# Reordering ScalarE's and VectorE's work within a unit, and the sync queue's loads and stores, in a fused attention and two-MLP kernel

## What was changed

In layer two the queue issues the load of x ahead of the store of y, and in layer one a load of v ahead of the store of x. In a unit ScalarE copies u1 first and u3 ahead of `side`, and takes `g_hi` of H11, H22 and H21 in both layers; VectorE takes `g_hi` of H12 in both, gates H21 at the head of the next unit, and adds sum22 ahead of `side`. ELU's Relu and Exp of H12 have `g_hi` of H21 between them. In the front, blocks T4 and X22 of the first segment, `dn_hi(0)` and two weight splits come earlier, one GpSimd wait is dropped, and TensorE does one more product `a_w` ahead of `product1(0)`.

```diff
@@ sync @@
             for s in range(1, NP - 1):
+                next_v(s + 1, 0)
                 store_x(s - 1)
-                next_v(s + 1, 0)
                 next_v(s + 1, 1)
...
             for p in range(NP - 2):
+                load_x(p + 2)
                 store_y(p)
-                load_x(p + 2)
@@ gpsimd @@
-            pool.wait_ge(c_dve, N_INV + 2 * KC)
@@ scalar @@
             nc.scalar.activation(small[:, 1:2], small[:, 1:2], ACT.Exp)
+            w1_hi(2)
+            w1_hi(3)
...
-            w1_hi(2)
             block_hi(0, X11)
+            block_hi(0, X21)
             aw_raw(0)
-            w1_hi(3)
             aw_raw(1)
             up_hi(0, 0)
-            block_hi(0, X21)
+            up_hi(0, 1)
             aw_raw(2)
-            up_hi(0, 1)
+            block_hi(0, T2)
             up_hi(0, 2)
             aw_raw(3)
-            block_hi(0, T2)
             copy_u1(0)
+            block_hi(0, T1)
+            dn_hi(0)
+            block_hi(0, T3)
             aw_raw(4)
-            block_hi(0, T1)
             copy_u2(0)
+            block_hi(0, T4)
             aw_raw(5)
-            block_hi(0, T3)
+            block_hi(0, X22)
+            aw_raw(6)
             copy_u3(0)
-            aw_raw(6)
             aw_raw(7)
-            dn_hi(0)
...
@@ scalar: side @@
-                if u == 0:
+                if u == 0 and s:
                     block_hi(s, T4)
                     block_hi(s, X22)
@@ scalar: unit @@
-                if U:
-                    g_hi(U - 1, H21)
                 if 0 < U < ALL:
                     copy_u1(U)
                 if u == 1 and s >= 1:
                     evacuate(s - 1, 1)
-                if U:
-                    nonlinear(U - 1, H12)
-                if U < ALL:
-                    nonlinear(U, H11)
                 if U and U - 1 < LAYER:
-                    g_hi(U - 1, H12)
+                    g_hi(U - 1, H21)
+                    gelu(U - 1, H12)
+                elif U:
+                    elu_first(U - 1, H12)
+                    g_hi(U - 1, H21)
+                    elu_second(U - 1, H12)
                 if U == ALL:
                     return
+                nonlinear(U, H11)
                 if U:
                     copy_u2(U)
-                if U < LAYER:
-                    g_hi(U, H11)
-                side(U)
+                g_hi(U, H11)
                 if U:
                     copy_u3(U)
+                side(U)
                 weights(U)
                 nonlinear(U, H22)
@@ vector @@
             up_lo(0, 0)
+            up_lo(0, 1)
             block_lo(0, X21)
-            up_lo(0, 1)
             up_lo(0, 2)
             block_lo(0, T2)
+            t_of(0, T3)
             block_lo(0, T1)
-            t_of(0, T3)
             t_of(0, T4)
             block_lo(0, T3)
+            block_lo(0, T4)
+            block_lo(0, X22)
@@ vector: unit @@
                 if U:
                     sum12_of(U - 1)
+                    gate(U - 1, H21)
                     g_lo(U - 1, H22)
                 if U < ALL:
                     sum11_of(U)
                 if U:
                     g_lo(U - 1, H21)
                     gate(U - 1, H12)
+                    g_hi(U - 1, H12)
                 if U < ALL:
                     gate(U, H11)
                 if U:
-                    if U - 1 >= LAYER:
-                        g_hi(U - 1, H12)
                     g_lo(U - 1, H12)
                 if U == ALL:
                     return
-                if U >= LAYER:
-                    g_hi(U, H11)
                 g_lo(U, H11)
+                sum22_of(U)
                 side(U)
-                sum22_of(U)
                 weights(U)
                 gate(U, H22)
-                gate(U, H21)
@@ tensor @@
-            for n in range(4):
+            for n in range(5):
                 a_w(n)
             product1(0)
             product2(0)
-            a_w(4)
+            a_w(5)
             product6(0)
             product5(0)
-            a_w(5)
+            a_w(6)
             product7(0)
-            a_w(6)
             a_w(7)
             product4(0)
             product3(0)
```

More of the change, by code:

```diff
@@ L551, in h_of, with h_ready @@
                 return {H11: sum11, H22: h22, H21: chain[U % 2], H12: sum2212}[x][:, 0:w]
-            def nonlinear(U, x):
-                n, w = block_of(U, x), width(pair_of(U))
-                h, to = h_of(U, x), act_out[:, n % 2, 0:w]
+            def h_ready(U, x):
                 if x == H21:
@@ L559, in nonlinear, with act_at, gelu, elu_first @@
                     act.wait_ge({H11: c_h11, H22: c_h22, H12: c_h12}[x], U + 1)
-                if n >= 2:
-                    act.wait_ge(c_gate, n - 1)
+                if block_of(U, x) >= 2:
+                    act.wait_ge(c_gate, block_of(U, x) - 1)
+            def act_at(U, x):
+                return act_out[:, x % 2, 0:width(pair_of(U))]
+            def gelu(U, x):
+                h_ready(U, x)
+                nc.scalar.activation(act_at(U, x), h_of(U, x), ACT.Tanh, scale=GELU_ALPHA / 2).then_inc(c_act, 1)
+            def elu_first(U, x):
+                h_ready(U, x)
+                nc.scalar.activation(act_at(U, x), h_of(U, x), ACT.Relu, scale=-1.0).then_inc(c_relu, 1)
+            def elu_second(U, x):
+                act.wait_ge(c_relu, block_of(U - LAYER, x) + 1)
+                nc.scalar.activation(act_at(U, x), act_at(U, x), ACT.Exp, scale=-1.0).then_inc(c_act, 1)
+            def nonlinear(U, x):
                 if U < LAYER:
-                    nc.scalar.activation(to, h, ACT.Tanh, scale=GELU_ALPHA / 2).then_inc(c_act, 1)
+                    gelu(U, x)
                 else:
-                    nc.scalar.activation(to, h, ACT.Relu, scale=-1.0).then_inc(c_relu, 1)
-                    act.wait_ge(c_relu, n - block_of(LAYER, 0) + 1)
-                    nc.scalar.activation(to, to, ACT.Exp, scale=-1.0).then_inc(c_act, 1)
+                    elu_first(U, x)
+                    elu_second(U, x)
             def g_hi(U, x):
@@ L812, in g_hi @@
                 dve.wait_ge(c_gate, n + 1)
-                dve.wait_ge(c_d, n - 3)
+                if n >= 4:
+                    dve.wait_ge(c_d, n - 3)
                 nc.vector.tensor_copy(g[0][:, x, 0:w], gated[:, n % 2, 0:w]).then_inc(c_ghi[x], 1)
```

## The program it belongs to

```python
qn = q / (norm(q, axis=1) + 1e-6); kn = k / (norm(k, axis=1) + 1e-6)   # q, k, v: (1, 6016, 256)
a = softmax(kn.T @ qn / tau)                  # 256 x 256
x = v @ a                                     # 6016 x 256
h = x @ w_in1;  x = (h * sigmoid(1.702 * h)) @ w_out1                   # w_in: 256 x 2048, w_out: 2048 x 256
h = x @ w_in2;  y = where(h > 0, h, exp(min(h, 0)) - 1) @ w_out2
```

## Where the time went without the edit

| what | value |
|---|---|
| time, median of 3 (lowest to highest) | 1167.57 us (1164.69 to 1167.78) |
| profiled execution: its time, its span | 1167.87 us, 1166.0 us |
| busy: TensorE, VectorE, ScalarE | 1063.3, 890.7, 767.8 us |
| mean granted TensorE clock | 0.971 of full speed |
| chain of waits that ended last | PE 37%, ACT 21%, DVE 19%, issue 17%, DMA 4% |
| the same chain, `raw<-x_scratch` (load of x) | 2% |
| load of x, 1024 KB, x5: issue to landing | 5.5 us |
| TensorE idle before L909 with `blk_hi`, x672 | 86.2 us, 44.8 of it ended by DVE `h` L792 |
| 128x512 operations: ACT `g_hi` L574, DVE `g_lo` L819, DVE gate L807 | 608, 682, 673 ns |

### Profiler output for the unedited kernel

How to read it: one execution, slowest core, us unless ns; L and a number is a source line. 1 busy time by engine, 2 the same in 40 slices (tenths; PEclk the granted TensorE clock), 3 DMA queues, 4 the chain that set the end, 5 groups by cost and what they waited for, 6 DMA issues and landing times.

```text
span 1166.0 us, 14447 instructions
## 1 busy us (share of the span) xinstructions
PE 1063.3 (91%) x4614; PEld 862.7 (74%) x4614; DVE 890.7 (76%) x1398; ACT 767.8 (66%) x1366; POOL 62.4 (5%) x54
## 2 busy tenths in 40 slices
PE   9769999999999999999989986999698699879996
PEld 8647777887887887888867765777576576667786
DVE  8859887877877878778987875877577577767776
ACT  7556776675675676677786674776567467557664
POOL 0133300000000000003320000000000000000000
PEclk9989999999999999999999998999899899989999
DMA  9811003002002011031120012001201200110111
GB/s 318 250 34 38 1 1 73 1 19 55 1 19 55 1 49 21 1 109 37 52 90 1 1 19 55 1 0 19 55 1 19 55 0 1 34 35 1 19 19 32
DMA packets 113531, 46.27 MB, mean 40 GB/s; under 512 B 98992, under 2 KB 104112, under 8 KB 112816
## 3 DMA queue, kind: packets, MB, share of 16 engines
q1 hardware_dynamic: 113456, 45.36, 14.9%
HBM read 33.03 MB, written 12.32 MB: 39 GB/s over the span
## 4 chain that ended last, share of the span: by engine, by line
PE 37%; ACT 21%; DVE 19%; issue 17%; DMA 4%; SPq 2%; DVEq 0%; ACTq 0%
PE bank L909 12%; PE bank L911 11%; PE bank L910 11%; ACT act_out L565 9%; ACT act_out L567 5%; DVE gated L807 4%; DVE g_hi L814 3%; DVE h L792 3%; ACT u L510 2%; DVE blk_lo L746 2%; DMA raw<-x_scratch 2%; ACT xo L586 2%; DVE g_lo L819 2%; PE bank L922 2%; DMA blocks<-in_v_dram 1%
## 5 line engine op out<-in xcount | busy, mean ns | idle before, releaser
L909 PE MATMUL bank<-blk_hi,w_up_hi 128*128 128x512 f32 (+1 forms) x672 | 274.1, 408 | 86.2 <-DVE h L792 44.8
L909 PE MATMUL bank<-g_hi,w_dn_hi 128*128 128x512 f32 (+1 forms) x768 | 297.4, 387 | 0.9 <-DVE g_lo L819 0.9
L910 PE MATMUL bank<-g_lo,w_dn_hi 128*128 128x512 f32 (+1 forms) x768 | 296.4, 386 | 0.0
L911 PE MATMUL bank<-g_hi,w_dn_lo 128*128 128x512 f32 (+1 forms) x768 | 296.2, 386 | 0.0
L819 DVE TENSOR_TENSOR g_lo<-gated,g_hi 128x512 fp32r<-128x512 f32 (+1 forms) x384 | 261.8, 682 | 22.6 <-ACT g_hi L574 15.1
L911 PE MATMUL bank<-blk_hi,w_up_lo 128*128 128x512 f32 (+1 forms) x672 | 263.7, 392 | 0.0
L910 PE MATMUL bank<-blk_lo,w_up_hi 128*128 128x512 f32 (+1 forms) x672 | 263.7, 392 | 0.0
L807 DVE SCALAR_TENSOR_TENSOR gated<-act_out,bank 128x512 f32<-128x512 f32 (+1 forms) x288 | 190.0, 673 | 78.2 <-ACT act_out L567 52.5
L909 PEld LDWEIGHTS bank<-blk_hi,w_up_hi 128*128 128x128 f32 x672 | 128.2, 191 | 147.4 <-DVE h L792 52.3
L574 ACT CAST g_hi<-gated 128x512 fp32r<-128x512 f32 (+1 forms) x288 | 174.8, 608 | 63.5 <-DVE gated L807 63.1
L909 PEld LDWEIGHTS bank<-g_hi,w_dn_hi 128*128 128x128 f32 x768 | 145.0, 189 | 29.1 <-DVE g_lo L819 1.3
(11 more groups left out here) (112 smaller groups left out, 855.3 us busy)
## 6 DMA issues: line engine op xcount, KB each, us to landing
qk<-in_q_dram SPq DMA_DIRECT2D x15, 384.0 KB, 3.7
qk<-in_k_dram SPq DMA_DIRECT2D x15, 384.0 KB, 4.9
x_scratch<-xo SPq DMA_DIRECT2D x10, 512.0 KB, 3.3
raw<-x_scratch SPq DMA_DIRECT2D x5, 1024.0 KB, 5.5
out_dram<-blocks SPq DMA_DIRECT2D x40, 128.0 KB, 2.7
blocks<-in_v_dram SPq DMA_DIRECT2D x36, 128.0 KB, 3.5
stage<-in_moe_w_in_dram SPq DMA_DIRECT2D x8, 512.0 KB, 7.7
stage<-in_moe_w_out_dram SPq DMA_DIRECT2D x8, 512.0 KB, 4.7
```

Of the source, the lines that this page charges most:

```text
L909: nc.tensor.matmul(out_ps, w_hi, x_hi, start=start, stop=False, skip_group_check=goes_on)
L910: nc.tensor.matmul(out_ps, w_hi, x_lo, start=False, stop=False, skip_group_check=goes_on)
L911: return nc.tensor.matmul(out_ps, w_lo, x_hi, start=False, stop=stop, skip_group_check=goes_on)
```

## On the chip

Change in run time: -8.5%.

The kernel took 1067.04 us (median of 4, 1065.93 to 1067.95) against 1167.03 us before: ratio 0.9146, 95% interval 0.913 to 0.9162.

The account below looks back on a forecast made before the run. TensorE was taken to bound both layers, its waiting being what could be won: 38 (load of x) + 12 (clock) + 15 (order in a unit) + 6 (layer one) + 4 (front) = 75 us, so 1093 us, range 1076 to 1117.

Parts of the forecast that it names:

- TensorE bounds both layers: Both layers: TensorE, about 91% busy, sets the limit, and what the change can win is its waiting, mostly in layer two.
- the term of 15 us for the order within a unit: Layer two: the u1 copy holds product6 for 17.8 us in 23 waits; moving copies and sum22 ahead gives 15 us.
- the 6 for layer one: Layer one, 170 to 600 us: similar waits of TensorE, about 12 us, give 6 us.
- a load of x behind the store of y held h22, four times: Layer two: four TensorE waits for h22, 37.9 us, come from x's load queued behind y's store; moving it takes 38 us off.
- the clock would give 12 us back: Layer two, after the four waits: the clock is lower, 0.94 against 1.00; 3 us each, 12 in all.
- the front gives 4 us: Front: product4(0) waited from 80.24 to 86.23 us for blk_lo; product3(0) still needs sum22, so only 4 us go.
- the added `g_hi` would not make ScalarE the limit: Layer two: ScalarE gets one more g_hi per unit (0.61 us) yet stays under the unit's 10.2 us of matmuls.
- the slower case: Layer two: ScalarE becomes the limit, 1 us in each of 48 units, x's load stays late: about 1185 us; slower 0.02.

## Afterwards

### Why the prediction was right in its direction and too small

The main cause of the 100 us: before, layer two was not bound by TensorE but by a turn of VectorE and ScalarE. VectorE spent 10.1 us from one h22 to the next, 2.25 of it waiting for ScalarE's Relu and Exp, and every side operation written ahead of sum22 added 0.6, to 11.3 us in half of the units, where TensorE needs 10.2 (45 matmuls, 0.227 us from one start to the next). VectorE's waits from 690 to 970 us (total, times, longest) name ScalarE and the load of x before:

```profile
DVE gated L807 <- ACT act_out L567: 53.6, 69, 1.4
DVE t_sum L741 <- DMA raw<-x_scratch: 24.9, 3, 8.4
```

and TensorE first after the change:

```profile
DVE bank L814 <- PE bank L925: 18.1, 24, 0.9
DVE h L808 <- ACT u L525: 12.1, 24, 0.5
```

On top, before, stood a load queued behind a store that VectorE itself had to release. With the load moved alone the kernel took 1133.4 us; with the side work moved behind sum22 as well, 1089.4; with the load and the rest of the new order in a unit, but the side work left in its place, 1087.5; with the order in a unit alone, 1116.9; with the front alone, 1155.9.

- **That TensorE bounds both layers** is the step that failed, in layer two, and the term of 15 us for the order within a unit failed with it; with the 6 for layer one the order stood at 21 us. It was priced by the waits in TensorE's matmul records (17.8 us in 23). Of the 100 us, 34.4 are the load's and 11.9 the front's by their own runs, which leaves some 54 for the order. The order alone, with queue and front as before, gave 50.9 us. Layer one had some 5 of it, close to the 6 predicted; layer two had the rest. The check was at hand: in layer two 561.5 us lie between the first copy of u1 and the last, and 47 units of 10.2 us or less make under 480, so over 81 us were lost there, where my terms explained 65.
- **That a load of x behind the store of y held h22, four times**, was right. The 38 us were 34.4. TensorE's waits for h22 also held 1.1 us each of VectorE's transposes and sums ahead of sum22; they stayed when only the load moved (4.3 us in four).
- **That the clock would give 12 us back** was wrong for the kernel as it stood. The clock did fall to half, but the load alone gave 34.4 us where VectorE had waited 33.1, so TensorE's slow matmuls were hidden behind VectorE. Only in the new order, where TensorE is the limit, did a stall of 8.4 us cost 9.6; there, by an estimate from the 16.3 us of matmuls that ran at half clock, some 8 us of the 38.5 are the clock's, so 2 a stall and not 3.
- **That the front gives 4 us** was too little: alone it gave 11.9. The chain was read from 80 us on, and the wait for block T3 before it was missed; with it TensorE had stood 9.5 us in three waits there, and one of 3.7 is left. That remaining wait, product3 behind sum22, was foreseen. These waits make 6 of the 11.9; the rest stays open.
- **That the added `g_hi` would not make ScalarE the limit** was right: it was 83% busy in layer two after the change (66.6 of 80 us), and units take 10.2 us. The time of the slower case, 1185 us, doesn't follow from its terms: 48 us more on 1167.6, with the 15, 6 and 4 us of the other terms off, make 1190.6.

In the sum, the load and the clock came out at 34 instead of 50 us, the order at 54 instead of 21, the front at 12 instead of 4. That the parts add up so nearly (34.4 + 50.9 + 11.9 = 97.2 of 100) holds for these three, each known to some 2 us; the two halves of the order overlap almost wholly, as either gave 44.0 or 45.8 us on top of the load and the whole some 54. The move of v's load was not run alone, but segments 1 to 5 took 409.5 us with the new order and the old load of v, and 408.8 after the whole change. A kernel with the load and the whole order but the old front was not run.

### What to carry to other kernels

Measure the distance between repeats of one instruction and set it against the busiest engine's work in a repeat before pricing single waits; a unit of 11.3 us with 10.2 us of matmuls says that something else sets the pace, even when TensorE reads 91% busy over the whole run. Then follow one turn of each engine and ask which one never waits for TensorE: work that nobody needs soon belongs into that engine's own wait, here behind the sum that starts the other engine's longest step. And a queue that works in written order should have the loads that need only free space ahead of the stores that need new results.

### What the runs showed that was not expected

TensorE's records hid much of its waiting: in the kernel before, its idle ahead of the up-products was 86.2 us by matmuls and 147.4 by the weight loads under them, and only the second fell by about what the kernel gained (95.7 of 100). And the half clock after a wait cost next to nothing (0.3 us a stall, within the spread) while another engine set the pace, and an estimated 2 us where TensorE did.

The two halves of the new order act differently in the two layers: in layer two either half alone brought nearly all of the gain, and in layer one neither brought 1 us, while both together brought 5.
